# Attention of a three-part kernel: products of probabilities and values issued for two heads in turn, with four buffers of turned probabilities

### What does this kernel compute?

```python
# q, k, v: (4 batches, 8 heads, 576, 64)
scores = scale * np.matmul(q, k.transpose(0, 1, 3, 2))
scores = np.where(masks[None, :, :, :], scores, -1000000000.0)   # 32 keys back, plain or every 4th
scores = scores - np.max(scores, axis=-1, keepdims=True)
attn = np.exp(scores)
attn = attn / (np.sum(attn, axis=-1, keepdims=True) + 1e-09)
return np.matmul(attn, v).astype(np.float32)
# then x = moe(x) over 2304 tokens x 512, then moe2(x) with 8 experts of 512x1024
```

### What does the change do?

Weighing is issued once for two units, at the step of the second: for each of the three tiles the product of head 0 and then that of head 1. The turned probabilities lie in four buffers instead of two, at another address, and ScalarE waits for the weighing of the pair that used a buffer last. The number and shapes of the products stay.

```diff
-RING = 8
+RING, TURNED = 8, 4
...
-        expo_t = at("expo_t", 55296, [P, 2, HALF * QT])
+        expo_t = at("expo_t", 64512, [P, TURNED, HALF * QT])
...
-            def weigh(b, kk):
+            def weigh_heads(b, kk):
 
                 k = UNITS_B * b + kk
-                c, h, j = kk // 4, kk // 2 % 2, kk % 2
-                side = kk // 2 % 2
+                c, h = kk // 4, kk // 2 % 2
                 pe.wait_ge(expo_t_ready, k + 1)
-                if j == 0 and (kk >= 4 or not isinstance(b, int) or b):
+                if kk >= 4 or not isinstance(b, int) or b:
 
                     pe.wait_ge(x_written, UNITS_B // 2 * b + kk // 2 - 1)
-                if h == 0 and j == 0:
+                if h == 0:
                     pe.wait_ge(v_loaded[c], 16 * b + 16)
-                rows = head_rows(j)
                 for t in range(HALF):
                     i = h * HALF + t
                     cols = slice(t * QT, (t + 1) * QT)
-                    last = nc.tensor.matmul(ps[rows, 4 + side, cols], v_t[:, c, j, i, :], expo_t[:, kk % 2, cols],
-                                            start=True, stop=True)
-                last.then_inc(pv_ready, 1)
+                    for j in range(2):
+                        last = nc.tensor.matmul(ps[head_rows(j), 4 + h, cols], v_t[:, c, j, i, :],
+                                                expo_t[:, (kk - 1 + j) % TURNED, cols], start=True, stop=True)
+                last.then_inc(pv_ready, 2)
...
-                    if due(kk, WEIGH_LAG, phase):
-                        weigh(*back(b, kk, WEIGH_LAG))
+                    if (kk - WEIGH_LAG) % 2 and due(kk, WEIGH_LAG, phase):
+                        weigh_heads(*back(b, kk, WEIGH_LAG))
...
                 act.wait_ge(transposed, k + 1)
-                if kk >= 2 or not isinstance(b, int) or b:
-                    act.wait_ge(pv_ready, k - 1)
-                nc.scalar.activation(expo_t[:, kk % 2, :], ps[:, 2 + kk % 2, 0:HALF * QT], ACT.Copy
+                if kk >= 4 or not isinstance(b, int) or b:
+                    act.wait_ge(pv_ready, k - 2 - kk % 2)
+                nc.scalar.activation(expo_t[:, kk % TURNED, :], ps[:, 2 + kk % 2, 0:HALF * QT], ACT.Copy
                                      ).then_inc(expo_t_ready, 1)
```

### What did one profiled run look like?

One profiled execution on the slowest core, in us unless ns is written; L12 is line 12 of the kernel. 1 busy time (PEld: TensorE's weight loads), 2 busy tenths in 40 slices (PEclk: granted clock), 3 DMA queues, 4 the chain that ended last, 5 costly groups with the idle time before them and its releaser, 6 DMA issues.

```text
span 2132.6 us, 34927 instructions
## 1 busy us (share of the span) xinstructions
PE 2103.9 (99%) x12100; PEld 1932.7 (91%) x12100; DVE 1468.3 (69%) x2620; ACT 643.4 (30%) x1439; POOL 471.1 (22%) x445
## 2 busy tenths in 40 slices
PE   9999999999999999999999999999999999999999
PEld 8889999999988889989899998989998988888897
DVE  6997454554567876666666666666667888888887
ACT  7753221222232222222222222222223333333332
POOL 6632000000121111111111111111123333333331
PEclk9999999999999999999999999999999999999999
DMA  6410100000001101100110110011012212121121
GB/s 186 128 43 1 59 30 0 30 20 10 0 3 38 40 21 39 39 29 30 39 39 20 39 39 31 28 39 39 20 40 103 75 59 79 59 69 69 59 79 59
DMA packets 69871, 97.62 MB, mean 46 GB/s; under 512 B 4544, under 2 KB 43456, under 8 KB 69824
## 3 DMA queue, kind: packets, MB, share of 16 engines
q1 hardware_dynamic: 69824, 97.03, 13.5%
HBM read 92.29 MB, written 4.72 MB: 45 GB/s over the span
## 4 chain that ended last, share of the span: by engine, by line
PE 91%; DVE 6%; issue 1%; ACT 1%; POOL 0%; DMA 0%; DVEq 0%; SPq 0%; ACTq 0%; POOLq 0%
PE ps L621 18%; PE ps L623 18%; PE ps L622 18%; PE ps L697 11%; PE ps L699 11%; PE ps L698 11%; PE ps L544 1%; PE ps L578 1%; DVE row_max L1059 1%; DVE denom L1072 1%; DVE act_lo L1191 1%; DVE w_lo L1259 0%; PE ps L540 0%; DVE acc L1312 0%; DVE acc L1357 0%
## 5 line engine op out<-in xcount | busy, mean ns | idle before, releaser
L1314 DVE SCALAR_TENSOR_TENSOR acc<-ps,prob,acc 128x512 f32<-128x512 f32 x528 | 382.3, 746 | 129.5 <-PE ps L623 129.5
L697 PE MATMUL ps<-x,w_hi 128*128 128x384 f32 x1344 | 454.7, 338 | 6.3 <-DVE u_c L1279 3.9
L621 PE MATMUL ps<-w_hi,h_hi 128*128 128x512 f32 x1152 | 449.7, 390 | 5.3 <-DVE acc L1314 5.3
L699 PE MATMUL ps<-x,w_lo 128*128 128x384 f32 x1344 | 452.5, 337 | 0.0
L698 PE MATMUL ps<-x,w_hi 128*128 128x384 f32 x1344 | 451.5, 336 | 0.0
L623 PE MATMUL ps<-w_hi,h_lo 128*128 128x512 f32 x1152 | 450.5, 391 | 0.0
L622 PE MATMUL ps<-w_lo,h_hi 128*128 128x512 f32 x1152 | 450.4, 391 | 0.0
L457 POOL TENSOR_TENSOR w_sum<-w_raw 128x256 f32<-128x256 f32 x64 | 48.0, 750 | 1045.7 <-DMA w_raw<-w 1045.7
L697 PEld LDWEIGHTS ps<-x,w_hi 128*128 128x128 f32 x1344 | 253.6, 189 | 19.8 <-issue 8.0
L621 PEld LDWEIGHTS ps<-w_hi,h_hi 128*128 128x128 f32 x1152 | 216.6, 188 | 49.4 <-issue 4.5
L623 PEld LDWEIGHTS ps<-w_hi,h_lo 128*128 128x128 f32 x1152 | 216.6, 188 | 45.5
(11 more groups left out here) (130 smaller groups left out, 3057.4 us busy)
## 6 DMA issues: line engine op xcount, KB each, us to landing
w_raw<-w SPq DMA_DIRECT2D x128, 512.0 KB, 3.8
v_t<-v_win SPq DMA_DIRECT2D x16, 384.0 KB, 4.4
k_t<-kT SPq DMA_DIRECT2D x16, 288.0 KB, 3.0
q_pad<-qT SPq DMA_DIRECT2D x32, 144.0 KB, 3.9
result<-acc SPq DMA_DIRECT2D x5, 768.0 KB, 3.6
w_raw<-w_gate SPq DMA_DIRECT2D x6, 512.0 KB, 3.6
w_raw<-w_val SPq DMA_DIRECT2D x6, 512.0 KB, 4.6
w_raw<-w_out SPq DMA_DIRECT2D x6, 512.0 KB, 5.5
```

What stands on the lines that cost most here:

```text
L621: nc.tensor.matmul(dst, wh, xh, start=(m == 0), stop=False)
L697: nc.tensor.matmul(dst, hi, x_hi, start=(opens and c == 0), stop=False, skip_group_check=True)
L699: last = nc.tensor.matmul(dst, lo, x_hi, start=False, stop=(c == HALF_D - 1), skip_group_check=True)
L1314: nc.vector.scalar_tensor_tensor(out=o, in0=y, scalar=weight, in1=o, op0=ALU.mult, op1=ALU.add).then_inc(o_free, 1)
```

### How fast was the old version?

| | |
|---|---|
| time, median of 3 | 2132.61 us (2130.41 to 2135.12) |
| the profiled execution | 2134.38 us, span 2132.6 us |
| TensorE busy | 2103.9 us, 99% of the span |
| VectorE busy | 1468.3 us, 69% |
| ScalarE busy | 643.4 us, 30% |
| GpSimd busy | 471.1 us, 22% |
| granted TensorE clock, mean | 0.996 |

### What was expected?

TensorE was taken to set attention's pace at 1.84 us a unit, with VectorE filling up next in later batches. Gains of 3 + 3 x 1.4 = 7.2 us gave 2125.5 us, range 2119 to 2131.

### Did it help?

New time over old: 0.9976, so close to no change.

The time falls from 2132.83 us (20 runs, 2130.28 to 2135.12) to 2128.42 us (20 runs, 2125.73 to 2129.18). The ratio is 0.9976, 95% interval 0.9969 to 0.9983: faster by 0.24%, or 4.4 us by the medians; the interval reaches from 0.17 to 0.31%. The prediction was 2125.5 us, range 2119 to 2131.

What follows compares the result with a forecast made beforehand.

Steps and rivals of the forecast that it cites:

- The overlap was read from the router's products: Attention's weighing on TensorE: neighbouring products overlap about two deep, as in the router, so a pass falls from 107 to 55 to 65 ns.
- The saving on TensorE: Attention stage: a unit loses 0.25 to 0.3 us of 1.84 us, or 16 to 19 us over 64 units.
- The first batch: First batch of attention, ScalarE busy 24.88 of 29.41 us: it can give about 3 us.
- The three looped batches: The three other batches of attention: each gives 1 to 2 us before VectorE is full, counted as 3 x 1.4.
- The end is otherwise untouched: Behind attention: little of the saving reaches the end, which is otherwise unchanged because everything there waits for TensorE.
- The strongest rival: Attention: VectorE and ScalarE set the same period as before, time stays 2131 to 2133 us; within 0.2% had chance 0.26.

### Why was the prediction right, and which term was too large?

The main cause of the measured outcome: the two heads' products write different halves of the 128 partitions, and issued next to each other they run side by side on TensorE. Twelve passes take 0.65 us instead of 1.28, and two units 2.92 us instead of 3.68. With a small full-width product put between the two heads' products, and the buffers, waits and pairing kept, the passes took 0.64 us a head again and the kernel 2137.68 us instead of 2128.42; the small product's own 0.32 us a pair is a part of that. With the four buffers alone the old kernel took 2132.32 us, the same as without them.

Point by point:

- **The overlap was read from the router's products**, at most 87 ns a pass where full-width passes start 170 to 180 ns apart, and carried over as an estimate of 55 to 65 ns for a pass of weighing, which alone takes 107. Measured: 54 ns. This step held. The Trainium skill, "TensorEngine Tiling (Array Packing)", Key Properties, says that different tiles of the array can execute in parallel; the trace agrees, 12 passes in 0.65 us.
- **The saving on TensorE was put at 0.25 to 0.3 us a unit; it was 0.38.** The weighing gave 0.63 us a pair. The rest, 0.13 us a pair, is what surrounds it: from the turning to the next product are 0.34 us where that is a weighing and 0.25 where it is a mask, and from mask to scores 0.20 us behind a weighing and 0.16 elsewhere. Half of these changes are gone when two units are weighed at once. The prediction priced only the passes. The Trainium skill, in the same section, says that a change of tiling mode drains the engine; the trace fits it with the 0.09 us more into the weighing, but no run shows that a drain is the reason.
- **The first batch was to give about 3 us; it gave 3.58.** VectorE has no extra work there, and TensorE sets the pace before and after (busy 25.52 of 26.30 us, then 21.89 of 22.72).
- **The three looped batches were to give 1 to 2 us each, 4.2 in all; they gave 0.68, 0.41 and 1.61, or 2.7.** This term was too large, though its reason was right: VectorE is full first. In batch 1 after the change it is busy 27.06 of 29.53 us. The prediction read VectorE's 27.28 us of 30.50 as the load of an even batch (its windows were also cut half a batch late, so its "first batch" held half of the next) and took up to two thirds of the idle time as usable. It is not: VectorE's load is uneven, the split of the next weights falls into the second half of a batch, and TensorE, faster now, waits there (17.3 us of waits at the weighing in the stage, 4.2 before). In batch 1 after the change the first eight units took 12.87 us and the last eight 16.66, VectorE being busy for 15.67 of these; without the split the last eight took 13.02. With the split moved out of the loop a batch took 25.89 us with the change and 29.41 without it, 3.5 us apart; the two kernels then took 2126.03 and 2139.36 us, one run each, 13.3 us apart instead of 4.4. Of the 6.1 us a batch that TensorE was freed of, 2.6 do not arrive even then, and their cause stays open.
- **"The end is otherwise untouched" failed.** From the last scores to the next stage's first product the time grew from 13.65 to 15.32 us. 1.16 us of the 1.67 are VectorE's queue: it started the maxima of the last unit at 118.80 us after the change and at 123.92 before, 3.97 and 2.81 us behind the start of that unit's scores. From these maxima on the rest took 11.35 us instead of 10.84. There the clock came in: TensorE's new gaps were followed by stretches at 1.2 GHz, the last from 119.2 to 126 us, where the kernel before had none. With the gaps shortened by repeated transposes the clock stayed at 2.4 GHz, and the same rest took 10.24 us (118.76 to 129.00): 1.1 us is the clock's. With the three products of one head issued before those of the other, and no repeated transposes, the clock stayed up too, and the rest took 10.25 us. The totals do not tell this from noise (2127.26 us and 2127.54 against 2128.42, intervals of the ratios to the kernel before 0.9968 to 0.9986, 0.9966 to 0.9985 and 0.9969 to 0.9983).
- **The strongest rival, that ScalarE and VectorE keep the old period**, was half true: in the looped batches nearly so (29.53 against 30.21 us), in the first batch not at all.

By the terms: 3.58 + 2.70 - 1.67 = 4.6 us, against the predicted 7.2 and the measured 4.4. The mechanism and the order of the limits were right; the size was too large by 2.8 us, and the time lies in the range of 2119 to 2131 us because that range was wide, 1.6 to 13.6 us of gain by the 2132.6 us from which the prediction started.

### What carries over to other kernels?

Products that fill only half of the array's columns should be issued next to those for the other half, with nothing full-width between them; look for such a case in the trace, as the router's was here, to price it. When an engine with no slack is made faster, what can be gained is not the idle share of the next engine but what its busiest stretch leaves: look at windows of half a batch, not of a batch (here 12.87 and 16.66 us, where the whole batch looked 92% full). And look at the seam behind the stage, where queued work of the new bottleneck and a lower clock take part of the gain back.

### What did the hardware show unexpectedly?

- Strict alternation isn't needed for the overlap. With the three products of one half issued before the three of the other, the second half's passes began, as the starts are read, 0.22 us behind the first's and ran beside them; twelve took 0.86 us, against 0.65 alternated and 1.28 in separate units.
- One full-width product between the halves, 8 elements wide, took away the whole overlap and cost 0.32 us itself.
- A core that does the same work sooner can get a lower clock: after windows of 2 us in which TensorE worked 0.55 and 0.38 us, the granted clock was near half for about 3 us. A slightly slower order of the same products kept the upper clock and reached the next stage at 129.97 us, against 130.15.
